# Loading the last weight chunk of the first stage earlier in the DMA queue's order

## The edit

The last chunk (chunk 7) is asked for in the same loop as chunks 4 to 6. The store of the running rows comes next, then k of the second pair, then the wait for that store and the load of kb of the first pair; the wait for the first pair's preparation and q of the second pair come behind these.

```diff
             load_q(0)
             load_k(0, 0)
-            for c in range(4, FT - 1):
+            for c in range(4, FT):
                 load_w0(c)
+            store_rel()
             load_k(1, 1)
+            e.wait_ge(rel_stored, 64)
+            load_kb(0, 0)
             e.wait_ge(prep_step, PREP)
             load_q(1)
-            store_rel()
-            load_w0(FT - 1)
-            e.wait_ge(rel_stored, 64)
-            load_kb(0, 0)
             load_kb(1, 1)
             e.wait_ge(klo_ready, 1)
             load_k(2, 0)
```

## What the kernel has to compute

```python
# causal attention with a bias from running sums of max(s, 0); 4 batches, 8 heads, 576 positions, 64 wide
scores = scale * (q @ k.T) ; cum = cumsum(maximum(s, 0))
scores = where(causal, -1e9, scores + minimum(-(cum[:, None] - cum[None, :]), 0))
x = softmax(scores) @ v                        # 2304 tokens x 512
# first MLP
x = ((x @ w1) * (x @ w2)) @ w3 @ w_out         # 512 -> 1024 -> 1024 -> 512
# second MLP
h = x @ w_in
ln = layernorm(h * softmax(h)) * g_ln
return ln @ w_out2
```

## Baseline

| | |
|---|---|
| time, median of 3 runs | 742.36 us (742.12 to 744.43) |
| the profiled execution's own time | 744.44 us |
| its span in the trace | 742.6 us |
| TensorE (PE) busy in the span | 732.0 us, 99% |
| TensorE in the chain that ended last | 91% |
| DMA in that chain | 3% |
| q load, median from issue to landing (32 loads) | 4.3 us |
| k load, median from issue to landing (32 loads) | 4.5 us |

### Its profile

One profiled execution on the slowest core, in us unless ns is written; L12 is line 12 of the kernel. 1 busy time (PEld: TensorE's weight loads), 2 busy tenths in 40 slices (PEclk: granted clock), 3 DMA queues, 4 the chain that ended last, 5 costly groups with the idle time before them and its releaser, 6 DMA issues.

```text
span 742.6 us, 12743 instructions
## 1 busy us (share of the span) xinstructions
PE 732.0 (99%) x4790; PEld 670.0 (90%) x4790; DVE 346.2 (47%) x782; ACT 289.8 (39%) x639; POOL 220.7 (30%) x192
## 2 busy tenths in 40 slices
PE   9979999999999999999999999999999999999998
PEld 7868988898889999999999999999988888888886
DVE  4627666766672213302212122124566565665653
ACT  5328787778783222312212223124223322222321
POOL 4935999999960693000000000000000000000000
PEclk9999999999999999999999999999999999999999
DMA  8699678777730256000000000004100000000001
GB/s 254 192 224 275 163 190 210 174 189 191 188 102 1 81 183 246 2 1 0 0 0 0 0 0 0 0 1 147 80 15 14 28 17 26 28 14 28 14 29 43
DMA packets 27787, 62.21 MB, mean 84 GB/s; under 512 B 5360, under 2 KB 13552, under 8 KB 27248
## 3 DMA queue, kind: packets, MB, share of 16 engines
q1 hardware_dynamic: 27760, 61.86, 29.7%
HBM read 45.38 MB, written 11.75 MB: 77 GB/s over the span
## 4 chain that ended last, share of the span: by engine, by line
PE 91%; DMA 3%; ACT 2%; POOL 1%; SPq 1%; issue 1%; DVE 1%; DVEq 0%; ACTq 0%; POOLq 0%
PE ps L699 27%; PE ps L762 13%; PE ps L817 13%; PE ps L791 13%; PE ps L624 6%; PE ps L656 5%; PE ps L598 3%; PE ps L599 2%; PE ps L800 2%; DMA kraw<-kT 1%; PE ps L669 1%; ACT prob L875 1%; PE ps L549 1%; PE ps L607 1%; PE ps L606 1%; PE ps L677 1%
## 5 line engine op out<-in xcount | busy, mean ns | idle before, releaser
L523 POOL TENSOR_TENSOR st<-st,mhalf 128x1 f32<-128x1 f32 x18 | 9.9, 551 | 433.0 <-DVE st L1205 433.0
L699 PE MATMUL ps<-x_hi,wa_hi 128*128 128x384 f32 x384 | 128.7, 335 | 0.4 <-issue 0.4
L699 PE MATMUL ps<-x_hi,wa_lo 128*128 128x384 f32 x384 | 128.3, 334 | 0.0
L699 PE MATMUL ps<-x_lo,wa_hi 128*128 128x384 f32 x384 | 128.3, 334 | 0.0
L1127 DVE TENSOR_TENSOR ab<-a_sb,ps 128x384 f32<-128x384 f32 x48 | 26.6, 554 | 189.6 <-ACT a_sb L908 189.6
L875 ACT ACTIVATE prob<-prob,nmax 128x128 f32<-128x128 f32 (+2 forms) x144 | 82.8, 576 | 30.5 <-DVE nmax L1092 30.4
L699 PEld LDWEIGHTS ps<-x_hi,wa_hi 128*128 128x128 f32 x384 | 72.1, 188 | 0.7 <-issue 0.7
L908 ACT ACTIVATE a_sb<-ps 128x384 f32<-128x384 f32 x48 | 23.6, 492 | 124.9 <-PE ps L699 124.9
L699 PEld LDWEIGHTS ps<-x_lo,wa_hi 128*128 128x128 f32 x384 | 72.1, 188 | 0.0
L699 PEld LDWEIGHTS ps<-x_hi,wa_lo 128*128 128x128 f32 x384 | 72.1, 188 | 0.0
L762 PE MATMUL ps<-ab_hi,wo_lo 128*128 128x384 f32 x192 | 64.2, 334 | 0.0
(11 more groups left out here) (132 smaller groups left out, 1466.4 us busy)
## 6 DMA issues: line engine op xcount, KB each, us to landing
qraw<-qT SPq DMA_DIRECT2D x32, 288.0 KB, 4.3
kraw<-kT SPq DMA_DIRECT2D x32, 288.0 KB, 4.5
kb<-kst SPq DMA_DIRECT2D x16, 288.0 KB
out<-osb SPq DMA_DIRECT2D x18, 256.0 KB, 2.0
vv<-v_main SPq DMA_DIRECT2D x16, 256.0 KB, 4.6
raw<-w SPq DMA_DIRECT2D x8, 512.0 KB, 5.4
gw_dram<-gw_split SPq DMA_DIRECT2D x4, 1024.0 KB, 4.8
w_two<-w3T SPq DMA_DIRECT2D x5, 512.0 KB, 4.6
```

Source lines behind the costliest of these rows:

```text
L699: mm = e.matmul(o, x[:, f, ws], y[:, k, :], start=(k == 0 and t == 0), stop=(k == KT - 1 and t == 2))
```

## A guess before measuring

The prediction took TensorE to bound the kernel, with one stop in the first stage. Its terms, 3.95 + 1.89 - 0.15 = 5.7 us, taken from 742.36, gave 736.7 us, with a range of 735.5 to 739.8.

## Timing with the edit

New time over old: 0.9936, so faster.

The changed kernel takes 739.28 us (median of 5 runs, 738.78 to 739.49). The kernel before took 744.43 us in the five runs beside it (742.12 to 745.15); three of these five are the runs that the prediction had, with their median of 742.36. The ratio is 0.9936, with a 95% interval from 0.9918 to 0.9955: faster by 0.45 to 0.82%. The profiled execution took 739.49 us, and its span is 737.7 us.

A forecast was written before the change was run, and what follows sets the result against it.

The forecast's parts named there:

- the wait: First stage, TensorE before chunk 7: its wait of 3.95 us for the late load goes.
- the slow clock behind it: Chunk 7 on TensorE, behind the pause: it took 7.33 us, not 5.44; without the pause 1.89 us more is gained.
- the tail of a matmul: TensorE before chunk 7: some 0.15 us taken off the saving for the tail of the last matmul.
- TensorE keeps its pace: Last chunk of the first stage: without the pause TensorE should keep 5.44 us a chunk, giving 1.89 us more.
- The bill: Second pair's preparation ends near 49 us, some 5 us later than 44.59; 6 us of slack remain before its scores.
- Its strongest way to a slower kernel: k and q late, GpSimd slowed by VectorE: preparation ends at about 63, kernel some 744.3 us; chance of slower 0.04.
- Everything behind starts earlier by as much: After the first stage: what follows, nearly all TensorE, starts earlier by the whole 5.7 us.
- the base: Whole kernel: the time the saving was taken from, 742.36 - 5.7 = 736.7 us.

## Review

### Why the prediction was right, and what was off in it

**Main cause.** The kernel became faster because TensorE no longer stops for the last weight chunk of the first stage. Before, it stood idle for 3.8 us and then ran part of the chunk at half its clock, which together made 5.7 us of the profiled execution. With that one load moved forward alone, and all other loads in their old order, the kernel took 739.3 us, as with the whole change (739.3). With all other loads in their new order and the chunk asked for at 39.7 us, TensorE stopped for 3.6 us again and the kernel took 744.05 us beside 744.21 before.

**The terms of the sum.** The prediction took 3.95 us for the wait, 1.89 us for the slow clock behind it, and 0.15 off for the tail of a matmul, 5.7 us together. All three held: TensorE's idle time before the chunk was 3.79 us, which is 3.95 less the tail; between the two profiled executions the stretch from the first matmul of chunk 1 to the end became 731.2 - 725.4 = 5.8 us shorter; and chunk 7 took 5.44 us like the others. The clock's term was tried by itself: with the pause filled by 60 matmuls of zeros that add nothing, and the load as late as before, the chunk took 5.54 us and not 7.33, and the median fell by 1.9 us (interval 0.4 to 2.5).

**TensorE keeps its pace.** The prediction expected this without the stop, and it did: the granted clock of 48 to 52 us rose from 0.60 to 1.00. The page "TensorE: Matmul & The Clock Gate" of the Trainium skill (section "Part 1: The HAM clock gate") says that the clock has two levels and falls to the lower one after the engine has been idle; the traces agree, with matmuls 0.43 us apart behind the idle stretch and 0.23 us apart without it.

**The bill.** The prediction saw the second pair's preparation end near 49 us, some 5 us later, with 6 us of slack left. It ended at 50.3 us, 5.7 us later, and 6.0 us were left before its scores at 56.3. Its strongest way to a slower kernel, k and q so late that the preparation ends past the old start of the scores, did not come: q was asked for at 37.7 us and was there at 43.3, and GpSimd's work behind it took 6.9 us, as before.

**Everything behind starts earlier by as much.** The prediction took the gain of the stage over to the end of the kernel, and this held as well: the last copy of the stage came 55.38 - 50.56 = 4.82 us earlier, and the span became 742.6 - 737.7 = 4.9 us shorter. The 4.8 are the 5.7 less 0.85 us by which this execution was late from the start, where the first loads landed later and the first low part took 1.33 us and not 0.69. The change touches neither, and the kernel before with only the zeros added also began chunk 1 late in its trace, at 11.92 us instead of 11.43.

**The step that was off: the base.** The prediction took 5.7 us from the median of three runs, 742.36, and came to 736.7, which is 2.6 us below the measured 739.28. Its rows, the slow clock among them, came from an execution of 744.44 us with a mean granted clock of 0.997. 744.44 - 5.7 = 738.7 would have been within 0.6. By the medians of the five runs on each side the change brought 744.43 - 739.28 = 5.2 us. So the mechanism and the size of the saving were right; that the time still fell into the range, 0.5 us below its upper end of 739.8, in spite of the wrong base, was owed to the width of the range. The median of three was not a fair base, because the kernel before spreads: in 26 later runs it took 741.0 to 746.5 us, and the six with a mean granted clock of 0.999 or more average 742.4, the six with 0.995 average 745.6. As an estimate, executions that met no slow clock lead to the same time with the wait alone: 742.4 - (3.95 - 0.15) = 738.6. How much of the slow clock an execution meets differs from run to run, and a saving that contains 1.9 us for it must be taken from the time of the execution that shows it. That the first two runs, 742.12 and 742.36, had met little of it is likely, but their clock was not recorded.

### What to carry to other kernels

In a queue that issues in program order, a load is late by every wait ahead of it; compare the time at which its slot comes free with the time at which it is asked for. A short stop of TensorE can cost more than its length, through the clock behind it (here 1.9 us behind 3.8 us of idle time), and that part varies from run to run. So take a saving from the time of the execution whose rows you read, not from a median of other executions.

### What the runs showed that was not expected

- Most of the spread went with the stop before chunk 7. With it, 26 runs of the kernel before lie within 5.5 us (741.0 to 746.5); without it, five runs of the changed kernel lie within 0.71 us, four with the chunk alone within 0.73, and four with the chunk asked for at 32 us within 1.76. The slow clock is a part of it and not the whole: with the pause filled and the clock at full speed ten runs still lie within 2.0 us.
- The clock did not fall at the same point of the stop in two traces. In the kernel before it was at full speed through the idle 3.8 us and fell at 48.8 us, 0.8 us after TensorE had started again (granted clock 1.00 up to 48.8 us, 0.50 from 49.2 to 51 us); with the load late in the new order, behind an idle 3.6 us, it was at 0.50 from 48.4 us on, before TensorE started again at 48.74. What decides this was not traced.
- Moving a load to a later place in the queue can send others out much earlier: with the load of chunk 7 behind them, and not ahead of them as in the changed kernel, the stores of the running rows went out at 22.5 us and not at 29.6, since the chunk's wait for its slot no longer stood ahead of them.
- GpSimd's 128x128 copy of the q tails took 3.22 us beside VectorE's low part of the running rows (22.94 to 26.98 us in the changed kernel's trace) and 0.30 us when VectorE was idle (at 44.34 us); the long copy ended at 27.15 us, just behind VectorE's 26.98. The 128x1024 copy just ahead of it started together with that low part, at 22.92 us, and took 1.07 us, against 1.05 us with VectorE idle. The page "SBUF — State Buffer" of the Trainium skill (section "SBUF: two separate sides") says that a VectorE operation with two SBUF inputs and one of GpSimd lock a shared port pair against each other; the 3.22 and 0.30 us agree with that, and no run tested it.
